# A long convolution ahead of two expert layers: the spectrum kept in SBUF by halves, with another form of stage one

**Trace summary.** One profiled execution on the slowest core, in us unless ns is written; L12 is line 12 of the kernel. 1 busy time (PEld: TensorE's weight loads), 2 busy tenths in 40 slices (PEclk: granted clock), 3 DMA queues, 4 the chain that ended last, 5 costly groups with the idle time before them and its releaser, 6 DMA issues.

```text
span 2308.2 us, 34896 instructions
## 1 busy us (share of the span) xinstructions
PE 1945.8 (84%) x10057; PEld 1494.2 (65%) x10057; DVE 1268.9 (55%) x4025; ACT 949.1 (41%) x2046; POOL 722.9 (31%) x618
## 2 busy tenths in 40 slices
PE   7886898699823889787978787977869999999998
PEld 3343444355511667566766666766669999999998
DVE  2223777422277676656666666411346666666665
ACT  2334787522111333333333333433335555555554
POOL 0001000000043434443535344545423434343434
PEclk9998999899955899899989899988979999999999
DMA  6876999778684011111111101101078888888885
GB/s 189 262 233 218 303 307 307 233 192 208 177 321 174 21 38 28 41 28 41 31 41 29 43 26 45 48 29 34 26 251 285 277 284 277 283 277 285 276 286 173
DMA packets 161012, 382.26 MB, mean 166 GB/s; under 512 B 29813, under 2 KB 88876, under 8 KB 135581
## 3 DMA queue, kind: packets, MB, share of 16 engines
q1 hardware_dynamic: 120749, 287.59, 39.3%
q10 hardware_dynamic: 11696, 57.94, 7.2%
q0 software_dynamic: 28480, 35.66, 5.4%
HBM read 273.07 MB, written 109.13 MB: 166 GB/s over the span
## 4 chain that ended last, share of the span: by engine, by line
PE 55%; issue 16%; POOL 9%; DMA 9%; DVE 7%; SPq 2%; ACT 1%; another core or an unknown queue 1%; ACTq 0%; DVEq 0%; POOLq 0%
PE bank L951 8%; PE bank L952 8%; PE bank L953 8%; POOL sorted L1659 5%; PE bank L864 5%; DMA arena<-in_dft_mid_dram 4%; POOL xr L1650 4%; PE bank L767 3%; PE bank L768 2%; DMA arena<-in_h_dram 2%; PE bank L688 2%; PE bank L689 2%; PE bank L788 2%; PE bank L885 2%; PE bank L750 2%
## 5 line engine op out<-in xcount | busy, mean ns | idle before, releaser
L1154 ACT ACTIVATE arena<-bank 128x356 f32<-128x356 f32 x512 | 238.4, 469 | 534.9 <-PE bank L887 396.7
L864 PE MATMUL bank<-arena 128*128 128x356 f32 x1024 | 405.5, 479 | 0.0
L1553 DVE SCALAR_TENSOR_TENSOR hlo<-bank,hhi 128x374 fp32r<-128x374 f32 x544 | 297.7, 548 | 191.7 <-ACT hhi L1187 131.4
L1687 POOL DMA_INDIRECT out_dram<-orow,slot x204 | 247.1, 1212 | 381.8 <-DVE slot L1592 324.6
L1187 ACT ACTIVATE hhi<-bank 128x374 fp32r<-128x374 f32 x544 | 262.7, 483 | 251.9 <-PE bank L953 208.9
L1650 POOL DMA_INDIRECT xr<-conv_y,idx x192 | 214.7, 1118 | 204.2 <-PE bank L828 135.0
L885 PE MATMUL bank<-xhi,wsp 128*128 128x356 f32 x512 | 259.9, 508 | 14.0 <-ACT arena L1154 9.0
L1659 POOL DMA_INDIRECT sorted<-arena,slot x192 | 196.7, 1024 | 145.1 <-DVE slot L1332 79.1
L951 PE MATMUL bank<-xhi,wsp 128*128 128x374 f32 x544 | 193.2, 355 | 3.2 <-DMA wsp<-w_split 3.2
L1631 POOL TENSOR_TENSOR wsp<-arena,wsp 128x1024 fp32r<-128x1024 f32 x16 | 41.2, 2580 | 467.7 <-ACT wsp L1104 467.7
L864 PEld LDWEIGHTS bank<-arena 128*128 128x128 f32 x1024 | 187.1, 196 | 0.7
(11 more groups left out here) (216 smaller groups left out, 3700.3 us busy)
## 6 DMA issues: line engine op xcount, KB each, us to landing
wsp<-w_split SPq DMA_DIRECT2D x136, 1024.0 KB, 5.4
arena<-spec_a SPq DMA_DIRECT2D x90, 320.0 KB, 3.5
spec_a<-arena ACTq DMA_DIRECT2D x16, 1600.0 KB
spec_b<-arena SPq DMA_DIRECT2D x90, 256.0 KB, 3.6
arena<-spec_b SPq DMA_DIRECT2D x16, 1280.0 KB
arena<-in_dft_mid_dram SPq DMA_DIRECT2D x90, 192.0 KB, 4.4
arena<-in_moe_w_dram SPq DMA_DIRECT2D x32, 512.0 KB, 6.3
w_split<-wsp ACTq DMA_DIRECT2D x16, 1024.0 KB, 5.9
```

Source lines behind the costliest of these rows:

```text
L864: r = mm(bank[Z1[t % 2]][:, 0:T1], w2raw[u][:, f * D:(f + 1) * D], h32[:, f, :], start=(f == 0), stop=(f == FC - 1))
L1154: nc.scalar.activation(h32[:, f, :], bank[H1[q % len(H1)]][:, 0:T1], ACT.Relu).then_inc(m_hh[0], 1)
L1553: v.scalar_tensor_tensor(hl[:, f, 0:T], bank[f % 4][:, 0:T], 0.0, hh.bitcast(F32)[:, f, 0:T], ALU.max, ALU.subtract).then_inc(m_hl[m_], 1)
L1687: nc.gpsimd.indirect_dma_start(out=out[:, :], out_offset=place(slot2[u][0:n, s:s + 1]), in_=orow[3 * u + s][0:n, :], in_offset=None, bound ...
```

**Old kernel.**

| what | value |
|---|---|
| time, median of 3 runs (lowest, highest) | 2304.06 us (2296.08, 2305.45) |
| the profiled execution's own time, its span | 2310.03 us, 2308.2 us |
| TensorE, VectorE, ScalarE, GpSimd busy, share of the span | 84%, 55%, 41%, 31% |
| moved by DMA | 382.26 MB |
| first load of stage two issued | 203.16 us |
| last copy of stage two (`zout`) begins | 439.98 us |
| first loads of stage three issued | 443.10 us |

**Reference program.**

```python
def _attn_ref(x, h):                      # x: 4 x 5696 x 128, h: 5696 x 128, float32
    L = 2 * S
    Xf = np.fft.rfft(x, n=L, axis=1)
    Hf = np.fft.rfft(h, n=L, axis=0)
    y = np.fft.irfft(Xf * Hf[None], n=L, axis=1)[:, :S, :]
...
def reference(**kwargs):
    attn_out = _attn_ref(x, h)
    x = attn_out.reshape(B * S, D)        # 22784 tokens of 128
    x = _moe_ref(x, ...)                  # 8 experts, each with a capacity of 2848 tokens
    return _moe2_ref(x, ...)              # 8 experts, by the largest logit
```

**Modification.** The spectrum of half of the frequencies (45 of 90) is held in SBUF as `spec` (128 x 45 x 640), and stages one and two run twice, once for each half. In stage one x is now the stationary operand (89 rows by 128 columns, the 64 residues of two channels, one every 64 elements) and the tables are the moving one (90 columns). Eight channels make a group of 8 products in two PSUM banks, which ScalarE and VectorE each copy into `spec` with two instructions. One sequence of x, or h, is loaded whole (89 x 8192 elements) in pieces of 64 channels, and once for each half of the frequencies. In stage two GpSimd does the addition, there are three product buffers, the inverse runs three steps behind and its copy four. The loops of both stages are unrolled, and padding rows are gone.

```diff
-        a_d = scratch("spec_a", [K1, 2, R2, SEQH])
...
+            spec = cv("spec", [P, KH, SEQH])
+            xin = [cv(f"xin{i}", [P, XW]) for i in range(2)]
...
+        def group_of(w, r, g):
+            both = group_bank(w)[R2 * g:R2 * (g + 1), :].rearrange("p (h c) -> p h c", h=2)[:, :, 0:PU * 2 * KH]
+            return both.rearrange("p h (u r k) -> p r k h u", u=PU, r=2)[:, r, :, :, :]
+        def spec_of(w, r, g):
+            s0 = w // PERB * D + g * (D // 2) + w % PERB * 2 * PU
+            return spec[R2 * r:R2 * (r + 1), :, s0:s0 + 2 * PU].rearrange("p k (h u) -> p k h u", h=2)
...
+            xv = x.rearrange("b (n m) (g d) -> b n m g d", m=R2, g=2)
+            def load_x(b):
+                for g in range(2):
+                    half = xin[b % 2][:, XW // 2 * g:XW // 2 * (g + 1)].rearrange("p (m d) -> p m d", m=R2)
+                    for r0, r1 in split(N1):
+                        src = xv[b, r0:r1, :, g, :] if b < B else hv[r0:r1, :, g, :]
+                        sp.dma_start(half[r0:r1], src).then_inc(x_ld[b % 2], 16)
...
+            load_x(0)
+            load_x(1)
...
+            for hf in range(2):
+                if hf:
+                    sp.wait_ge(s2_z, KH)
+                    load_x(1)
+                for b in range(2, B + 1):
+                    sp.wait_ge(s1_pe, NGR * hf + PERB * (b - 1))
+                    load_x(b)
+                sp.wait_ge(s1_pe, NGR * hf + PERB * B)
+                for k in range(KH * hf, KH * hf + NB2):
+                    load_m(k)
+                if hf == 0:
+                    sp.wait_ge(s1_pe, NGR)
+                    load_x(0)
+                for k in range(KH * hf, KH * hf + KH):
+                    if k % KH + NB2 < KH:
+                        load_m(k + NB2)
+                    store_z(k)
...
-                        mm(bank[q][0:K1, :], fwd1[0:KP, 0, :], xs, start=True, stop=True).then_inc(s1_re, 1)
-                        mm(bank[2 + q][0:K1, :], fwd1[0:KP, 1, :], xs, start=True, stop=True).then_inc(s1_im, 1)
...
+                xs = xin[b % 2][0:N1, :].rearrange("p (c d) -> p d c", d=D // 2)
+                for u in range(2 * PU):
+                    o = u // PU * 512 + u % PU * 2 * KH
+                    last = mm(group_bank(w)[:, o:o + 2 * KH], xs[:, d0 + u, :], fwd1[0:N1, :, KH * hf:KH * (hf + 1)],
+                              start=True, stop=True)
...
+                hs = spec[:, k % KH, SEQ:SEQH]
...
+                mm(bank[q][:, :], m_[:, R2:R2 + P], spec[:, k % KH, 0:SEQ], start=True, stop=True).then_inc(s2_x, 1)
+                if k % KH >= 3:
+                    inverse2(k - 3)
...
+                for r in range(2):
+                    last = copy(spec_of(w, r, 1), group_of(w, r, 1))
...
+                for r in range(2):
+                    last = v.tensor_copy(spec_of(w, r, 0), group_of(w, r, 0))
...
-                    v.tensor_tensor(prod[q][:, 0, :], prod[q][:, 0, :], prod[q][:, 1, :], ALU.add).then_inc(s2_p, 1)
...
+            for k in range(K1):
+                pool.wait_ge(s2_mul, 2 * (k + 1))
+                nc.gpsimd.tensor_tensor(prod[k % 3][:, 0, :], prod[k % 3][:, 0, :], prod[k % 3][:, 1, :], ALU.add).then_inc(s2_p, 1)
```

More of the change, by code:

```diff
@@ L46 @@
 KP = 96
+KH = K1 // 2
 SEQ = B * D
@@ L52 @@
 NB2 = 6
+PU = 4
+NGR = (B + 1) * (D // 2) // (2 * PU)
+PERB = NGR // (B + 1)
 ROW = 132
@@ L65 @@
 ARENA = 2 * N1 + 2 * 2 * G * SEQ + NB2 * (SEQH + MID) + 2 * (2 * D + 2 * SEQ + SEQ + SEQ)
+XW = R2 * D
+WORK2 = NB2 * MID + 2 * (2 * D + SEQ) + 3 * 2 * SEQ
+assert WORK2 <= XW
 FC = F // P
@@ L238, in build, with cv, carve_of, carve @@
         ys_d = scratch("sorted2", [E * REGION + T3, ROW])
-        bank = [ctx.enter_context(nc.psum_tensor(f"bank{i}", [P, 512], F32)) for i in range(8)]
-        arena = sb("arena", [P, ARENA])
-        at = [0]
[L247 to L263, removed]
+        wide = [ctx.enter_context(nc.psum_tensor(f"wide{i}", [P, 1024], F32)) for i in range(4)]
+        bank = [wide[i // 2][:, i % 2 * 512:(i % 2 + 1) * 512] for i in range(8)]
+        tabs = sb("tabs", [P, TABW])
+        wg1 = sb("wg1", [P, E])
+        idg = sb("idg", [P, D + E])
+        with ExitStack() as conv:
+            def cv(name, shape):
+                return conv.enter_context(nc.sbuf_tensor(name, shape, F32))
+            spec = cv("spec", [P, KH, SEQH])
+            xin = [cv(f"xin{i}", [P, XW]) for i in range(2)]
+            fwd1 = cv("fwd1", [P, 2, K1])
+            zout = [cv(f"zout{i}", [P, SEQ]) for i in range(2)]
+        def carve_of(base, at):
+            def carve(*dims):
+                n = int(np.prod(dims))
+                v = base[:, at[0]:at[0] + n]
+                at[0] += n
+                if len(dims) == 1:
+                    return v
+                names = "abcd"[:len(dims)]
+                return v.rearrange(f"p ({' '.join(names)}) -> p {' '.join(names)}",
+                                   **{k: d for k, d in zip(names, dims)})
+            return carve
+        at = [0]
+        carve = carve_of(xin[1], at)
         m_in = [carve(MID) for _ in range(NB2)]
@@ L266, in build @@
         xri = [carve(SEQ) for _ in range(2)]
[L267 to L270, removed]
+        prod = [carve(2, SEQ) for _ in range(3)]
+        assert at[0] <= XW
+        arena = sb("arena", [P, ARENA])
+        at = [0]
+        carve = carve_of(arena, at)
         inv1 = carve(2, N1)
         zin = [carve(2, G, SEQ) for _ in range(2)]
-        assert at[0] <= stage1_end
         yout = [carve(B, G * D) for _ in range(2)]
@@ L290, in build @@
         assert at[0] <= ARENA
-        tabs = sb("tabs", [P, TABW])
         def tab(name, p=P):
@@ L300, in build @@
         ones = sb("ones", [P, P], BF16)
-        wg1 = sb("wg1", [P, E])
-        idg = sb("idg", [P, D + E])
         lgt = [sb(f"lgt{i}", [P, 3 * GB, E]) for i in range(2)]
@@ L380, in build @@
         s_f1 = sem("s_f1")
-        s_xpad = sem("s_xpad")
-        s_zpad = sem("s_zpad")
         x_ld = [sem(f"x_ld{i}") for i in range(2)]
-        s1_re = sem("s1_re")
-        s1_im = sem("s1_im")
-        s1_h = sem("s1_h")
+        s1_pe = sem("s1_pe")
         s1_act = sem("s1_act")
         s1_dve = sem("s1_dve")
-        a_st = [sem(f"a_st{i}") for i in range(2)]
-        a_ld = [sem(f"a_ld{i}") for i in range(NB2)]
+        m_ld = [sem(f"m_ld{i}") for i in range(NB2)]
         s2_h = sem("s2_h")
@@ L470, in parts_of, with group_bank @@
             return [(i, a, b) for i, (a, b) in enumerate(zip(PARTS, PARTS[1:] + (nb,)))]
+        def group_of(w, r, g):
[4 more added lines that the diff above has]
+            return spec[R2 * r:R2 * (r + 1), :, s0:s0 + 2 * PU].rearrange("p k (h u) -> p k h u", h=2)
+        def group_bank(w):
+            return wide[(2, 0, 1, 3)[w % 4]]
         H1 = (0, 1, 2)
@@ L505, in _, with store_z, load_m @@
             sp.dma_start(fwd1[0:KP, :, :], fwd1_d[:, :, :]).then_inc(s_f1, 16)
[L508 to L524, removed]
+            xv = x.rearrange("b (n m) (g d) -> b n m g d", m=R2, g=2)
+            hv = h.rearrange("(n m) (g d) -> n m g d", m=R2, g=2)
+            def load_x(b):
[4 more added lines that the diff above has]
+                        sp.dma_start(half[r0:r1], src).then_inc(x_ld[b % 2], 16)
+            bvk = b_d.rearrange("k r n s -> k (r n) s")
+            def store_z(k):
+                sp.wait_ge(s2_zc, k + 1)
+                sp.dma_start(bvk[k:k + 1].rearrange("k p s -> (k p) s"), zout[k % 2][:, :]).then_inc(z_st[k % 2], 16)
+            def load_m(k):
+                if k % KH >= NB2:
+                    sp.wait_ge(s2_z, k - NB2 + 1)
+                sp.dma_start(m_in[k % NB2][:, :], mid_d[k:k + 1].rearrange("k p s -> (k p) s")).then_inc(m_ld[k % NB2], 16)
+            load_x(0)
+            load_x(1)
             sp.dma_start(tabs[:, :], tables_d[:, :]).then_inc(s_const, 16)
@@ L561, in _ @@
             sp.dma_start(inv1[0:KP, :, :], inv1_d[:, :, :]).then_inc(s_i1, 16)
-            sp.wait_ge(s_zpad, 2)
             bv = b_d.rearrange("k r n s -> k r (n s)")
@@ L675, in _ @@
             pe.wait_ge(s_f1, 16)
[L677 to L687, removed]
-                        mm(bank[q][0:K1, :], fwd1[0:KP, 0, :], xs, start=True, stop=True).then_inc(s1_re, 1)
-                        mm(bank[2 + q][0:K1, :], fwd1[0:KP, 1, :], xs, start=True, stop=True).then_inc(s1_im, 1)
-                        mm(bank[4 + q][0:K1, 0:D], fwd1[0:KP, 0, :], hs, start=True, stop=True)
-                        last = mm(bank[4 + q][0:K1, D:2 * D], fwd1[0:KP, 1, :], hs, start=True, stop=True)
-                        last.then_inc(s1_h, 1)
@@ L694, in _, with stage1 @@
[L694 to L699, removed]
+            def stage1(hf, w):
+                b, d0 = w // PERB, w % PERB * 2 * PU
+                if w % PERB == 0:
+                    pe.wait_ge(x_ld[b % 2], 64 * (hf * (3 if b % 2 == 0 else 2) + b // 2 + 1))
+                if w >= 4:
+                    pe.wait_ge(s1_act, NGR * hf + w - 3)
```

(176 more changed lines are left out.)

**After the run.** The edit cost 11.4% of the run time.

The changed kernel takes 2568.95 us (median of 10 runs, 2552.68 to 2571.87), the kernel before 2304.75 us (10 runs): a ratio of 1.1137, 95% interval 1.1111 to 1.1164. It is 264 us slower, where some 40 us less were forecast.

A forecast was written before the change was run, and what follows sets the result against it. Transfers were taken to bound the old stage two, ScalarE's copies the new. Stage one's 94 + 80, stage two's 198 and 15 for draining, refilling and a table load gave 387 us against 440; 10 held back, 2262 us predicted, range 2215 to 2335.

The forecast's parts named there:

- Stage three and the experts stay as they are: Everything after stage two of the convolution: claimed unchanged, with no time added or saved.
- Stage one was forecast at 174 us: Stage one: about 94 us for the first half with its first load, 80 for the second, against 203 before.
- 14 us a sequence of 64 products: Stage one on TensorE: products of 128 columns at 0.22 us each, bound by weights; 70 us for a half.
- the forecast rate: Stage one on TensorE: 0.22 us for each product of 128 columns.
- Transfers of x in pieces of 256 bytes: Stage one's loads: 9.6 us a 2.9 MB chunk at 305 GB/s, assumed about 15 us because no row priced such pieces.
- the prediction took the transfers for the limit: Stage two before: 0.79 MB a step at 305 GB/s; the change leaves 0.46 MB, 1.5 us a step.
- the addition on GpSimd: Stage two: the add of 512 columns takes about 1.3 us on GpSimd and hides.
- 2.2 forecast: Stage two step: ScalarE's four copies bind at 2.13 us, 2.2 with semaphores; 90 steps cost 198 us instead of 237.
- The way that was named to a slower kernel: Stage one's loads: pieces at half the assumed rate, 30 us a chunk, stage one 300 us, kernel about 2375; slower 0.20.

**Why the prediction was wrong.**

The main cause is TensorE's clock in the third stage of the convolution. The change dropped the zero rows that padded its products from 90 to 96 rows. With 90 rows TensorE stayed at 1.2 GHz for the whole stage, though it was busy all the time, and the stage took 344 us instead of 184: 160 of the 264 us that were lost. With only these six rows put back the changed kernel's stage was at 2.4 GHz after 6 us and took 184.3 us again, and the kernel took 2385 us; with only these rows taken out of the old kernel, that one went from 2290 to 2455 us. Why six rows of zeros do this is open. A page of the Trainium skill, "TensorE: Matmul & The Clock Gate", says under "Part 1: The HAM clock gate" that "the default state is throttled, and activity releases the throttle". In this trace TensorE worked for 295.99 of 296 us over 90 rows and the granted clock stayed at 0.50; the measurement decides.

Point by point:

- "Stage three and the experts stay as they are" was the step that failed most. The prediction looked at lines with another algorithm and passed over a change of the row count that seemed to save work; it put at nothing a term that measured 160 us. The experts did stay: 1674 us from the logits on, against 1681.
- Stage one was forecast at 174 us, against 203 before, and took 307. It was taken at 14 us a sequence of 64 products, from products whose weights lie side by side, at 2.4 GHz. It took 28 us: 0.44 us a product. The weights are read at every 64th element, and that alone halves the rate: with 96 rows eight products took 3.50 us while the granted clock was still 1.00. With the weights side by side (the same work on x in another order) eight took 1.81 us at 2.4 GHz, the forecast rate, but after a 10 us wait for x the clock was at 1.2 GHz and they took 3.42 us, with 89 rows and with 96. So neither repair paid much. Beside 2385 us with stage three repaired alone, the kernel took 2402 with 96 rows in stage one, 2382 with the weights side by side as well, and 2388 with the weights side by side and 89 rows.
- Transfers of x in pieces of 256 bytes were assumed to take 15 us a sequence. The first, issued at 1.20 us, let TensorE start at 23.3: 22 us. That size was too small too, but TensorE's 28 us hid all but the first load.
- In stage two the prediction took the transfers for the limit, and they fell from 305 to 182 GB/s. But the addition on GpSimd did not hide. VectorE's first product took 1.34 us beside it instead of 0.69, and that product lies in the ring that passes through TensorE, ScalarE and VectorE, so a step took 2.49 us, against 2.56 before and 2.2 forecast. With the addition back on VectorE a step took 2.17 us, and stage two was 25 us shorter. The Trainium skill's "SBUF — State Buffer", under "Who interferes with whom", names this: a VectorE instruction with two SBUF inputs contends with a GpSimd instruction that reads SBUF. The trace agrees: a first product that ran while GpSimd was idle (at 434.46 us) took 0.69 us, the next ones, beside the addition, 1.25 and 1.41.
- The way that was named to a slower kernel, small pieces at 30 us a sequence, was not the one that came.

What is left after stage three has its rows back, about 95 us, is mostly stage one. Why its products never bring the clock back is open. A wait for x alone is not the reason: with spaced weights and 96 rows the granted clock fell from 1.00 to 0.50 between 300 and 302 us while TensorE worked without a gap. A stage one that stays at 2.4 GHz throughout was not run.

**What to carry to other kernels.**

Zero rows that only seem to pad a product can carry the clock; here six of them were worth 160 us. Before a row count is cut, look at the granted clock of that stage, and after any change compare it in stages that the change seems to leave alone. Price a product by rows with the same layout of its weights; if none lies so, that is a risk to be named. An addition moved to an idle GpSimd is free only if VectorE's own instructions beside it keep their length.

**What the runs showed of the hardware.**

- Six rows of zeros shortened TensorE's records of a product in stage three by 42%: a mean of 1095 ns at 90 rows (granted clock 0.50) and of 632 ns at 96 (1.00, with a few cold ones among them), for products of 512 columns in float32, each of which leaves two records.
- Weights of 128 columns, 256 bytes apart, loaded at 0.22 us a record at either level of the clock; side by side at 0.113 us (2.4 GHz) and 0.214 us (1.2 GHz).
- The granted clock at the start of a trace can mislead. With side-by-side weights over 96 rows the row shows 1.00 in the first pass of stage one, while a group of eight products took 3.42 us (31.11 to 34.53 us between two copies), the time seen later at 0.50:

```profile
31.11 0.92 ACT L1058 COPY spec<-wide 64x360 f32<-64x360 f32 x2 [29.09 <-PE wide L710]
...
34.53 0.92 ACT L1058 COPY spec<-wide 64x360 f32<-64x360 f32 x2 [2.49 <-PE wide L710]
```

- In pieces of 256 bytes the 16 DMA engines were full at a mean of 152 GB/s, the start included, half of the 305 GB/s of the old stage two. Transfers of the changed kernel from 1 to 23 us:

```profile
DMA packets 12922, 3.34 MB, mean 152 GB/s; under 512 B 12826, under 2 KB 12922, under 8 KB 12922
...
q1 hardware_dynamic: 12922, 3.34, 117.1%
```
